# The mixture's fifth expert goes first and starts on tiles filled by the first twelve token tiles

**Profiler page.** How to read it: one execution, slowest core, us unless ns; L and a number is a source line. 1 busy time by engine, 2 the same in 40 slices (tenths; PEclk the granted TensorE clock), 3 DMA queues, 4 the chain that set the end, 5 groups by cost and what they waited for, 6 DMA issues and landing times.

```text
span 668.6 us, 17218 instructions
## 1 busy us (share of the span) xinstructions
PE 636.6 (95%) x6494; PEld 554.9 (83%) x6494; DVE 395.3 (59%) x1063; ACT 321.3 (48%) x674; POOL 88.7 (13%) x152
## 2 busy tenths in 40 slices
PE   7899986689999999999999999999999999999998
PEld 6788874577777888898899998889888988888896
DVE  3677875301111112597776678777777788777743
ACT  4799884011111123564545456654445575444433
POOL 4333542411111111200000002100000021000000
PEclk8999998899999999999999999999999999999999
DMA  9877849599598159722222222622222233222102
GB/s 165 182 163 170 198 133 394 188 337 336 182 309 285 63 182 337 228 67 80 79 80 64 64 63 59 211 79 80 80 63 64 64 110 111 64 63 64 33 0 95
DMA packets 113154, 93.41 MB, mean 140 GB/s; under 512 B 61820, under 2 KB 88960, under 8 KB 113088
## 3 DMA queue, kind: packets, MB, share of 16 engines
q1 hardware_dynamic: 96656, 54.00, 29.5%
q10 hardware_dynamic: 12496, 26.11, 11.4%
q0 software_dynamic: 3936, 12.43, 5.0%
HBM read 80.08 MB, written 12.84 MB: 139 GB/s over the span
## 4 chain that ended last, share of the span: by engine, by line
PE 87%; DMA 5%; DVE 3%; issue 2%; ACT 1%; ACTq 1%; another core or an unknown queue 1%; SPq 0%; DVEq 0%
PE bank L1059 30%; PE av L1001 27%; PE bank L960 9%; PE av L972 8%; DMA xin<-x_rows 4%; PE av L815 3%; PE bank L771 2%; PE bank L831 2%; PE bank L756 2%; DVE sm L1424 1%; PE av L929 1%; PE bank L861 1%; PE av L988 1%; PE bank L846 1%; DMA kraw<-in_k 1%
## 5 line engine op out<-in xcount | busy, mean ns | idle before, releaser
L1059 PE MATMUL bank<-o_hi,g_lo 128*128 128x512 f32 x288 | 114.1, 396 | 0.0
L1059 PE MATMUL bank<-o_hi,g_hi 128*128 128x512 f32 x288 | 113.9, 395 | 0.0
L1059 PE MATMUL bank<-o_lo,g_hi 128*128 128x512 f32 x288 | 113.5, 394 | 0.0
L1001 PE MATMUL av<-xc_hi,w_hi 128*128 128x384 f32 x344 | 89.5, 341 | 0.0
L1001 PE MATMUL av<-xc_hi,w_lo 128*128 128x384 f32 x344 | 88.3, 337 | 0.0
L1001 PE MATMUL av<-xc_lo,w_hi 128*128 128x384 f32 x344 | 88.2, 337 | 0.0
L1720 DVE TENSOR_TENSOR g_lo<-act,g_hi 128x384 fp32r<-128x384 f32 x96 | 53.3, 556 | 43.6 <-ACT g_hi L1292 40.4
L960 PEld LDWEIGHTS bank<-xeT,w1s 128*64 128x64 f32 x2176 | 69.8, 140 | 9.2 <-issue 6.9
L960 PE MATMUL bank<-xeT,w1s 128*64 128x64 f32 x2176 | 71.7, 225 | 4.8 <-issue 3.7
L1292 ACT CAST g_hi<-act 128x384 fp32r<-128x384 f32 x96 | 49.4, 515 | 51.4 <-DVE act L1713 49.4
L1001 PEld LDWEIGHTS av<-xc_hi,w_hi 128*128 128x128 f32 x344 | 63.0, 188 | 13.2 <-DVE act L1713 0.9
(11 more groups left out here) (177 smaller groups left out, 919.5 us busy)
## 6 DMA issues: line engine op xcount, KB each, us to landing
w2s<-in_moe_w ACTq DMA_DIRECT2D x7, 2048.0 KB
wor<-in_moe_w_out SPq DMA_DIRECT2D x24, 512.0 KB, 3.7
w1s<-in_moe_w ACTq DMA_DIRECT2D x5, 2048.0 KB, 16.8
wir<-in_moe_w_in SPq DMA_DIRECT2D x24, 256.0 KB
wir<-in_moe_w_in SPq DMA_DIRECT2D x48, 128.0 KB
qraw<-in_q SPq DMA_DIRECT2D x36, 128.0 KB
vnow<-in_v SPq DMA_DIRECT2D x36, 128.0 KB
kraw<-in_k SPq DMA_DIRECT2D x34, 128.0 KB
```

The source lines that it names most:

```text
L1001: last = pe.matmul(into[:, 0:GN], a[it % 2][:, W_AT[w], c, :], b[:, X_AT[x], c, :], start=(n == 0 and fresh), stop=(n == 3 * XQ * len(pair ...
L1059: last = pe.matmul(bank[tile][:, :], a[c][:, i * P:(i + 1) * P], b[it % 2][:, units(it)[c], :], start=(p == 0 and c in (0, 2) and n == 0), ...
```

**Starting point.**

| what | before |
| --- | --- |
| median of 3 runs | 667.98 us (662.34 to 668.65) |
| profiled execution, its own time | 670.56 us |
| span of the profiled execution | 668.6 us |
| granted clock of TensorE, mean | 0.987 |
| PE busy | 636.6 us, 95% |
| DVE busy | 395.3 us, 59% |
| ACT busy | 321.3 us, 48% |
| POOL busy | 88.7 us, 13% |
| share of the chain that ended last | PE 87%, DMA 5%, DVE 3%, issue 2% |
| DMA moved | 93.41 MB, mean 140 GB/s |

**Reference program.**

```python
x = np.ascontiguousarray(attn_out.transpose(0, 2, 1, 3)).reshape(B * S, H * D)   # 2304 x 512
do_compute = (x @ w_skip) > 0
xc = x[do_compute]
e_idx = np.argmax(xc @ w_gate, axis=1)          # gate_w = its softmax probability
for e in range(8):
    h = np.maximum(xc[mask] @ w1[e], 0.0)       # w1: 512 x 1024, w2: 1024 x 512
    y[mask] = gate_w[mask, None] * (h @ w2[e])
x[do_compute] = xc + y
h = x @ w_in                                    # 512 x 2048
out = (h * np.clip(h + 3.0, 0.0, 6.0) / 6.0) @ w_out
```

**Modification.** The experts are worked through in the order `SEQ`: 4, 0, 1, 2, 3, 5, 6, 7. When twelve token tiles have been routed, VectorE works out from the count at the twelfth how many tiles of 64 rows of expert 4 are already full (`whole`), and SyncE loads those tiles when only the first 12 scatters have landed (`s_scat4`); the tiles behind them wait for GpSimd's word that all scatters and the padding of expert 4 and of the next one have landed (`s_ready`). Expert 4 gets at least two tiles. The weights of the first expert come from SyncE as before; those of all the others are loaded by ScalarE's queue, the next two experts' after the first tile's work, the rest one by one after the end of a buffer's expert. GpSimd writes all padding. TensorE transposes the first rows ahead of the warming products (of seven rounds, two stay behind the transposes). VectorE places the last group's tokens after the table of tiles has been written. The core of the diff:

```diff
@@ -289,7 +292,12 @@
 
 
 
-        XT0, XM0, YC0, HC0, YS0 = 1, 1, 1, 4, 16
+        XT0, XM0, YC0, HC0, YS0, RD0 = 1, 1, 1, 4, 16, 64
+
+
+        LEAD = NE // 2
+        SEQ = [LEAD] + list(range(LEAD)) + list(range(LEAD + 1, NE))
+        ALIKE = [(slice(0, 1), slice(LEAD, LEAD + 1)), (slice(1, LEAD + 1), slice(0, LEAD)), (slice(LEAD + 1, NE), slice(LEAD + 1, NE))]
 
         SCALE = float(D) ** -0.5
         LOADS = 4 * 16
@@ -308,17 +316,14 @@
             eng.sem_inc(s_step, 1)
 
         def load_w1(eng, e, signal):
-            eng.dma_start(w1s[e % 3][:, :, :], moe_w1[e].rearrange("(c p) f -> p c f", p=P)).then_inc(signal, 16)
+            eng.dma_start(w1s[e % 3][:, :, :], moe_w1[SEQ[e]].rearrange("(c p) f -> p c f", p=P)).then_inc(signal, 16)
 
         def load_w2(eng, e, signal):
-            eng.dma_start(w2s[e % 3][:, :, :], moe_w2[e].rearrange("(c p) f -> p c f", p=P)).then_inc(signal, 16)
+            eng.dma_start(w2s[e % 3][:, :, :], moe_w2[SEQ[e]].rearrange("(c p) f -> p c f", p=P)).then_inc(signal, 16)
 
         def wait_w1(eng, e):
 
-            if e == 2:
-                eng.wait_ge(s_wsoft, 16)
-            else:
-                eng.wait_ge(s_wp1[e % 3], 16 * (e // 3 + (e % 3 < 2)))
+            eng.wait_ge(s_wp1[e % 3], 16 * (e // 3 + 1))
 
         def wait_w2(eng, e):
 
@@ -524,7 +529,6 @@
                 load_v(T)
             load_w1(sp, 0, s_wp1[0])
             load_w2(sp, 0, s_wp2[0])
-            load_w1(sp, 1, s_wp1[1])
 
             def load_rows(row):
 
@@ -546,27 +550,38 @@
                 halves = moe2_w_out.rearrange("(u f p) n -> p u f n", u=2, f=FP)
                 sp.dma_start(wor[it % 2][:, :, :], halves[:, :, it % FP, :]).then_inc(s_wor[it % 2], 16)
 
+
+
+            sp.sem_inc(s_ready, RD0)
+            sp.wait_ge(s_whole, 1)
+            later = sp.value_load(whole[0:1, 0:1], min_val=RD0 + 1 - TMAX, max_val=RD0 + 1)
+            sp.wait_ge(s_scat4, 16 * NTS)
+            sp.wait_ge(s_ready, later)
+            fixed(sp)
+            load_rows(slice(R0 + SEQ[0] * R, R0 + SEQ[0] * R + ET))
             sp.wait_ge(s_tbl, 1)
             for e, first, end in expert_tiles(sp, first_bounds(sp)):
+                base = R0 + SEQ[e] * R
                 if e == 0:
-
-                    sp.wait_ge(s_scat, 16 * NT)
-                    sp.wait_ge(s_pad0, 16 * 2)
-                elif e == 2:
-                    sp.wait_ge(s_pad, 16 * 2)
+                    with sp.Fori(0, end - 1) as t:
+                        sp.wait_ge(s_ready, t + later + 1)
+                        fixed(sp)
+                        sp.wait_ge(s_xet, t + 1 + XT0)
+                        sp.wait_ge(s_xmid, t + 1 + XM0)
+                        load_rows(bass.ds(t * ET + (base + ET), ET))
+                    continue
+                if e == 2:
+                    sp.wait_ge(s_padp, 16 * (NE - 2))
                 elif e == 4:
-                    sp.wait_ge(s_padp, 16 * (NE - 5))
-                    sp.wait_ge(s_yst, YS0)
                     load_w_in(0)
                 elif e == 5:
                     load_w_out(0)
-                elif e == 6:
                     load_w_in(1)
                 elif e == 7:
                     load_w_out(1)
                 with sp.Fori(0, end - first) as t:
                     g = first + t
-                    row = t * ET + (R0 + e * R)
+                    row = t * ET + base
                     sp.wait_ge(s_xet, g + XT0)
                     sp.wait_ge(s_xmid, g + XM0)
                     load_rows(bass.ds(row, ET))
@@ -665,7 +680,7 @@
                 pool.wait_ge(s_pos, T // GT + 1)
                 pool.indirect_dma_start(out=x_rows, out_offset=bass.IndirectOffsetOnAxis(ap=pos[:, T:T + 1], axis=0),
                                         in_=xall[:, T, :, :].rearrange("p h c -> p (h c)"), in_offset=None,
-                                        bounds_check=R0 + NE * R - 1, oob_is_err=False).then_inc(s_scat, 16)
+                                        bounds_check=R0 + NE * R - 1, oob_is_err=False).then_inc(s_scat4 if T < NTS else s_scat, 16)
 
             keys_before(0)
             values_before(0)
@@ -706,15 +721,17 @@
             for T in range(NT - 10, NT):
                 scatter(T)
 
-            pads = pad_rows(pool, range(4, NE))
+            pads = pad_rows(pool, range(2))
+            padding(pool, pads, s_pad0)
+            padding(pool, [(pads[0][0], pads[0][1] + ET)], s_yst)
             pool.wait_ge(s_tbl, 1)
-
             bounds = first_bounds(pool)
-            pool.wait_ge(s_scat, 16 * NT)
-            padding(pool, pads[-1:], s_yst)
-            padding(pool, pads[:-1], s_padp)
-            pool.wait_ge(s_xin, 64)
-            load_w1(pool, 2, s_wsoft)
+            later_pads = pad_rows(pool, range(2, NE))
+            pool.wait_ge(s_scat, 16 * (NT - NTS))
+            pool.wait_ge(s_pad0, 16 * 2)
+            pool.wait_ge(s_yst, YS0)
+            pool.sem_inc(s_ready, RD0)
+            padding(pool, later_pads, s_padp)
             for e, first, end in expert_tiles(pool, bounds):
                 with pool.Fori(0, end - first) as t:
                     pool.wait_ge(s_yc, first + t + 1 + YC0)
@@ -936,14 +953,12 @@
                         pe.matmul(bank[0][:, 0:2 * P], warm[:, 0:P], warm[:, :], start=True, stop=True)
 
             pe.wait_ge(s_warm, 2)
-            idle_turns(3)
+            pe.wait_ge(s_rkc, NG)
+            pe.wait_ge(s_xin, 32)
+            transpose_x()
+            idle_turns(2)
             pe.wait_ge(s_tbl, 1)
             bounds = first_bounds(pe)
-            idle_turns(2)
-            pe.wait_ge(s_scat, 16 * NT)
-            idle_turns(2)
-            pe.wait_ge(s_xin, 32)
-            transpose_x()
             for e, first, end in expert_tiles(pe, bounds):
                 wait_w1(pe, e)
                 fixed(pe)
@@ -1172,11 +1187,6 @@
             weigh(NG - 1)
 
 
-            pads = pad_rows(sc, range(4))
-            padding(sc, pads[:2], s_pad0)
-            sc.wait_ge(s_tbl, 1)
-            bounds = first_bounds(sc)
-
             def take_xe():
                 sc.copy(xeT[:, :, :, :].rearrange("p c h s -> p (c h s)"), bank[7][:, 0:DH]).then_inc(s_xetc, 1)
 
@@ -1206,17 +1216,29 @@
 
             sc.wait_ge(s_xet, 1 + XT0)
             take_xe()
-            padding(sc, pads[2:], s_pad)
-            load_w2(sc, 1, s_wp2[1])
+            sc.wait_ge(s_tbl, 1)
+            bounds = first_bounds(sc)
+
+            def tile_of_expert(g):
+
+                for m in range(FC // 2):
+                    sc.wait_ge(s_h, g * (FC // 2) + m + 1)
+                    sc.activation(hT[:, 2 * m:2 * m + 2, :], bank[m % 4][:, 0:2 * ET].rearrange("p (f s) -> p f s", f=2),
+                                  ACT.Relu).then_inc(s_hc, 1)
+                sc.wait_ge(s_xet, g + 2 + XT0)
+                take_xe()
+
             for e, first, end in expert_tiles(sc, bounds):
+                if e == 0:
+                    tile_of_expert(0)
+                    for n in (1, 2):
+                        if n == 2:
+                            sc.wait_ge(s_scat, 16 * (NT - NTS))
+                        load_w1(sc, n, s_wp1[n])
+                        load_w2(sc, n, s_wp2[n])
+                    first = 1
                 with sc.Fori(0, end - first) as t:
-                    g = first + t
-                    for m in range(FC // 2):
-                        sc.wait_ge(s_h, g * (FC // 2) + m + 1)
-                        sc.activation(hT[:, 2 * m:2 * m + 2, :], bank[m % 4][:, 0:2 * ET].rearrange("p (f s) -> p f s", f=2),
-                                      ACT.Relu).then_inc(s_hc, 1)
-                    sc.wait_ge(s_xet, g + 2 + XT0)
-                    take_xe()
+                    tile_of_expert(first + t)
                 if e == 4:
                     w_high(0)
                     w_rest_high(0)
@@ -1225,14 +1247,11 @@
                 elif e == 6:
                     w_high(1)
                     w_rest_high(1)
-                if e + 2 < NE:
+                if e + 3 < NE:
                     sc.wait_ge(s_y, end)
                     fixed(sc)
-                    if e == 0:
-                        sc.wait_ge(s_scat, 16 * NT)
-                    load_w2(sc, e + 2, s_wp2[(e + 2) % 3])
-                if e + 3 < NE:
                     load_w1(sc, e + 3, s_wp1[e % 3])
+                    load_w2(sc, e + 3, s_wp2[e % 3])
 
 
             def take_x(G, i):
@@ -1568,6 +1582,10 @@
             normalise(NT - 2)
             count(NG - 3)
             place(NG - 3)
+            then(dve.tensor_tensor(cnts[:, :], cb[:, GS, :], base0[:, :], ALU.subtract))
+            then(dve.tensor_scalar(full[:, :], cnts[:, SEQ[0]:SEQ[0] + 1], (1 - ET) / 2, -1.0 / ET, ALU.add, ALU.mult))
+            then(dve.tensor_scalar(full[:, :], full[:, :], ROUND, ROUND - (RD0 + 1), ALU.add, ALU.subtract))
+            dve.tensor_copy(whole[:, :], full[:, :]).then_inc(s_whole, 1)
             take_logits(NT - 4)
```

(43 more changed lines are left out.)

**Effect.** New time over old: 0.9899, so faster.

| what | before | after |
| --- | --- | --- |
| median of 13 runs each | 665.54 us (662.22 to 668.65) | 658.62 us (654.04 to 665.73) |
| ratio after / before, 95% interval | | 0.9899 [0.9868, 0.9929] |
| profiled execution, its own time; span | 670.56; 668.6 us | 665.73; 664.1 us |
| granted clock of TensorE, mean | 0.987 | 0.986 |

The changed kernel is faster by 1.0%, with an interval from 0.7% to 1.3%: by the ratio 6.7 us, and by its interval 4.7 to 8.8 us. Its profiled execution is the slowest of its 13, a slow run that the ratio leaves out, so it is read for what happens in it, and the ratio for what the change is worth.

The account below looks back on a forecast made before the run. TensorE was taken to be held by a hand-over through memory: 8.2 us from the earlier start, less 0.8 for VectorE operations, plus 0.8 for one load less and fewer stalls, 8.2 us in sum; forecast 660 us, range 655 to 665.

Parts of the forecast that it names:

- The first expert product at 124 us: At the hand-over from attention to experts, TensorE's first real product was put at 124 instead of 132.25, 8.2 us earlier.
- two rounds of warming products: On TensorE before the first expert product, these warming rounds still run, put at 2.15 us for one pair.
- The fifth expert has at least five tiles: In the expert stage, over 256 tokens for this expert; two thirds should fill two or three tiles early, no extra tile.
- Later tiles should keep their step of 8.09 us: In the later expert tiles, step unchanged, because weights for the next two experts have over 40 us to land.
- Four VectorE operations for 0.8 us: In the attention's tail, four more operations at about 0.2 us each, a cost of 0.8 us.
- 0.8 us back from a load less and fewer stalls in the second tile: In the expert stage, one 2 MB load less and up to 1.9 us of second-tile stalls, of which 0.8 was counted.
- The other side: Early rows queue behind 4 MB of weights, work starts at 132; later rows meet larger ScalarE loads: 671 us.
- The gain of 8.2 us: For the whole kernel: 8.2 us from the earlier start, less 0.8, plus 0.8.

**Why the prediction was right, but for one step.**

The main cause of the outcome is that the rows of the first tile are loaded before the last six scatters have landed. The changed kernel took 658.62 us against 665.54; with the wait for all scatters put back alone it took 662.31 us (ratio to before 0.9976, where the change has 0.9899), so about 5.1 of the 6.7 us that the ratio gives come from that wait (by the two intervals 2 to 8 us), and the rest of the change can't be told from nothing.

- The first expert product at 124 us, 8.2 us earlier than the 132.25 of the first trace: right. It started at 124.29. That this pair of traces differs by 8.0 us is in part luck, as the attention happened to end 2.4 us earlier (its last rank product at 116.27 instead of 118.70). Counted from that product, the hand-over is 8.0 us, against 13.55 in the first trace of before and 16.2 in its second, where the attention was not late; so by the hand-over alone the second trace gives the 8.2 us. One term was too small: two rounds of warming products were put at 2.15 us and took 3.22, with a granted clock of 0.64 from 120 to 125 us after a wait of 4.30 us for the rows; the second trace of before has 3.28 for them.
- The fifth expert has at least five tiles, and no extra tile is made: right. Both kernels make 17 tiles, and ScalarE's next loads after the first four come at 169.14, when five tiles are done.
- "Later tiles should keep their step of 8.09 us", because weights have over 40 us to land: this step failed, twice. The 8.09 us was the mark of the one execution that had been profiled. The kernel before, profiled again, has 7.71 us, and the changed kernel 7.70, so no gain came from it. And the early tiles of the changed kernel did not keep any step: ScalarE stood for 10 us at issuing the weights, and with the rows of the third tile late by 1.58 us and the relu behind ScalarE's loads by another 1.75 us, the second tile's second product came 11.2 us after the first tile's. In the profiled execution the expert stage became 145.25 us long, against 138.67 and 141.75 before, but that execution is the slowest of the 13, and its stand of 2.94 us in the sixth tile is in none of the four profiled variants. With the four loads split into two and two ScalarE's stand was gone, and the ratio came out at 0.9858 in one set of runs and 0.9896 in another, so what the stand costs the usual execution stays open.
- Four VectorE operations for 0.8 us: about right. They stand in the chain with 0.6 us together (108.48 to 109.11), too little to be seen in the time, as the end of the attention moves between 112.10 and 118.70 us from one execution to the next.
- 0.8 us back from a load less and fewer stalls in the second tile: open. The stand there is in all three profiles of the old order (1.87 and 2.33 us, and 2.60 us with one load moved to ScalarE) and in the second tile of none of the five with the new one, of which one has it in the sixth tile (2.94 us). In its place the changed kernel waits for the third tile's rows and, with all four loads in a row, for the relu (3.33 us together in its profile; 1.35 us with the loads split). No run measured this term by itself.
- The other side, rows held behind 4 MB of weights: it did not happen. The first rows were issued at 117.71 and transposed at 120.83. Its second half, later rows meeting ScalarE's loads, did happen in the second tile, and did not take the gain.

660 us was forecast and 658.62 measured. That they lie so close is partly luck: the median of before, measured beside the change, was 2.4 us lower than the one that the sum started from. The gain of 8.2 us was forecast, and the ratio gives 6.7 us; its interval reaches from 4.7 to 8.8 us, so whether any of the 8.2 us went back is not shown.

That rows and weights share the DMA engines is also in the Trainium skill, "DMA: Bandwidth & Descriptors", section "Issuing engines are not separate DMA queues": transfers started by different engines run on the same 16 DMA engines and interleave. The traces agree: with the loads split, SyncE's first row load of 65 KB took 2.34 us to land, and the one that it issued just behind ScalarE's first two weight loads took 7.78 us. The Trainium skill adds there that starting them on several engines only saves the time to start a transfer, usually small beside the transfer itself. In the profiled execution of the changed kernel starting a 2 MB load took ScalarE 0.38 us of the 10.1 us until it landed for the first, and 5.61 us of 24.0 us for the fourth in a row.

**What to carry to other kernels.**

Where a stage waits at a barrier through memory, look for a part of its work that only needs what landed earlier, and put that first. Here that shortened the hand-over by 8 us and the kernel by 6.7 us by the ratio. Be wary of several large loads in a row on the queue of an engine that computes for the next tile: here the third and fourth of 2 MB held ScalarE for 3.3 to 5.6 us each, and see in a trace whether they do. Before a step length is carried from a trace into a sum, see a second execution of the same kernel.

**What the runs showed of the hardware that was not expected.**

- The time that ScalarE needs to issue a 2 MB load depends on what it has issued: 0.38, 0.53, 3.90 and 5.61 us for four in a row; 0.38, 0.53, 0.37 and 0.90 us with a tile between the pairs. In the kernel before with one load moved to ScalarE the last load of two pairs, almost 8 us apart, still took 4.79 us.
- An execution can run most of its expert tiles 0.3 to 0.5 us slower with the same program and a full clock: 8.09 us a tile in one profile of the kernel before, 7.71 in the other. What makes it so is open. It was absent from every later profile, with the program shifted by 42 instructions and with a load moved to another queue too, so neither is shown to bring it or to cure it.
- 42 semaphore increments at the start of TensorE's program put its first product off from 1.73 to 8.03 us, and the kernel was 4.6 us longer (by the two intervals, 2 to 7).
- Both kernels have a stand of 2 to 3 us in TensorE's stream, with no releaser in the records, in the first tile of the second expert while the DMA engines are full (share 1.02 to 1.04 around it): 1.87 us at 145.28 and 2.33 us at 143.40 in the two profiles of before, 2.94 us at 179.38 in the changed one. In each of them one packet of 0.02 MB on the DMA queue for instructions falls in the stand (in the changed kernel, between 179 and 182.5 us). That instructions arrive late would fit, but it was not tested, and the four variants of the changed kernel have such packets between 170 and 190 us and no such stand.
